# Token pieces of 512 and 256 for the key and query projections, and the first gates' ranking on GpSimd

### What is the reference?

```python
def _moe_ref(x, w_gate, wq, wk, wv, wo):
    B, S, D = x.shape                      # 2, 768, 320
    E, Hd, K = wq.shape[0], wq.shape[-1], 2   # 4 experts of 64
    logits = x @ w_gate
    topk = np.argpartition(-logits, K, axis=-1)[..., :K]
    sel = np.take_along_axis(logits, topk, axis=-1)
    sel = sel - sel.max(-1, keepdims=True)
    w = np.exp(sel)
    w /= w.sum(-1, keepdims=True) + 1e-09
    out = np.zeros((B, S, D), dtype=np.float32)
    for e in range(E):
        q, k, v = x @ wq[e], x @ wk[e], x @ wv[e]
        scores = scale * (q @ k.transpose(0, 2, 1))
        scores = np.where(causal, -1000000000.0, scores)
        scores = scores - scores.max(-1, keepdims=True)
        a = np.exp(scores)
        a /= a.sum(-1, keepdims=True) + 1e-09
        ye = a @ v @ wo[e]
        for kk in range(K):
            out += (topk[:, :, kk] == e)[..., None] * w[:, :, kk:kk + 1] * ye
    return out

def reference(**kwargs):
    x = _attn_ref(...)      # the recurrence
    x = _moe_ref(x, ...)    # the experts
    return _moe2_ref(x, ...)  # the mixer
```

### What does the change do?

The two token pieces of every key and query projection become 0 to 511 and 512 to 767 in place of two of 384. The gates of batch 0 are computed in a new way: VectorE compares and subtracts (`first_tops`), GpSimd does nine small operations from the tie product to the sum (`first_gates`), and VectorE takes the reciprocal and the last product (`first_norm`). The scores of unit 0 wait on a new semaphore `lead_ok`, raised after the remainder of the first expert of each piece, and the wait for both experts moves to unit 1. The second load of the gates' input (`fi`) is issued behind the first tile's keys and queries, and there are 13 warm-up products in place of 10. The declarations of `rhalf`, `ghalf` and the semaphores are left out of the diff.

```diff
@@ -32,7 +32,7 @@
 HD = 40
 HD1 = HD + 1
 BLK = HALF + HD
-WARM_UP = 10
+WARM_UP = 13
 NEG = -1.0e30
 AFLOOR = -104.0
 
...
@@ -250,7 +252,10 @@
         freed = {s: sem("freed_" + s) for s in slot_names}
 
 
-        QJ = S // 2
+        Q_COLS = (slice(0, 512), slice(512, S))
+
+        def q_wide(j):
+            return Q_COLS[j].stop - Q_COLS[j].start
 
         def qk_steps(f):
 
...
@@ -506,7 +513,7 @@
         piece_in = [sem(f"piece_in{r}") for r in range(RW)]
         late_in = [sem(f"late_in{r}") for r in range(RW)]
         fin_out = [sem(f"fin_out{r}") for r in range(NG)]
-        GSTEPS = 13
+        RANKED, SUMMED, TOPS, RANKS, NORMS = 5, 9, 4, 8, 5
 
         NCONST = 4
         NPADS = 2 * RA + RC
@@ -591,7 +598,6 @@
         @block.sync
         def _(sp):
             sp.dma_start(fi[:, :, 0:P], fi_gates[:, :, 0:P]).then_inc(gates_in, 16)
-            sp.dma_start(fi[:, :, P:2 * P], fi_gates[:, :, P:2 * P]).then_inc(gates_more, 16)
 
             def load_qk(t):
                 r = t % RA
@@ -618,6 +624,8 @@
 
             for t in range(NT):
                 load_qk(t)
+                if t == 0:
+                    sp.dma_start(fi[:, :, P:2 * P], fi_gates[:, :, P:2 * P]).then_inc(gates_more, 16)
                 if t == 1:
                     sp.dma_start(fi[:, :, 2 * P:S], fi_gates[:, :, 2 * P:S]).then_inc(gates_rest, 16)
                 load_kv(t)
@@ -777,7 +785,7 @@
             def k_other(key, n, r):
 
                 j = key[4]
-                cols = slice(j * QJ, (j + 1) * QJ)
+                cols = Q_COLS[j]
                 if r:
                     after_read(pool, key)
                 else:
@@ -789,6 +797,32 @@
             for n, key in enumerate((k0, k1)):
                 for r in range(2):
                     k_other(key, n, r)
+            def first_gates():
+
+                pool.wait_ge(gstep, 3)
+                eq, gt = [a[:, :, :, :].rearrange("p n e j -> p n (e j)") for a in (cmp_eq, cmp_gt)]
+                nc.gpsimd.tensor_tensor(eq, eq, tie[:, :, :].rearrange("p e j -> p (e j)").unsqueeze(1)
+                                        .to_broadcast([P, CHUNKS, E * E]), ALU.mult).then_inc(rank_ok, 1)
+                pool.wait_ge(rank_ok, 1)
+                nc.gpsimd.tensor_tensor(gt, gt, eq, ALU.add).then_inc(rank_ok, 1)
+                pool.wait_ge(rank_ok, 2)
+                nc.gpsimd.tensor_tensor(rhalf[:, :, :, :], cmp_gt[:, :, :, 0:2], cmp_gt[:, :, :, 2:4], ALU.add)\
+                    .then_inc(rank_ok, 1)
+                pool.wait_ge(rank_ok, 3)
+                nc.gpsimd.tensor_tensor(rank[:, :, :], rhalf[:, :, :, 0], rhalf[:, :, :, 1], ALU.add).then_inc(rank_ok, 1)
+                pool.wait_ge(rank_ok, 4)
+                nc.gpsimd.tensor_scalar(rank[:, :, :], rank[:, :, :], 1.5, None, ALU.is_lt).then_inc(rank_ok, 1)
+                pool.wait_ge(rank_ok, RANKED)
+                pool.wait_ge(gexp_ok, 1)
+                nc.gpsimd.tensor_tensor(gexp[:, :, :], gexp[:, :, :], rank[:, :, :], ALU.mult).then_inc(rank_ok, 1)
+                pool.wait_ge(rank_ok, 6)
+                nc.gpsimd.tensor_tensor(ghalf[:, :, :], gexp[:, :, 0:2], gexp[:, :, 2:4], ALU.add).then_inc(rank_ok, 1)
+                pool.wait_ge(rank_ok, 7)
+                nc.gpsimd.tensor_tensor(gsum[:, :], ghalf[:, :, 0], ghalf[:, :, 1], ALU.add).then_inc(rank_ok, 1)
+                pool.wait_ge(rank_ok, 8)
+                nc.gpsimd.tensor_scalar(gsum[:, :], gsum[:, :], 1e-9, None, ALU.add).then_inc(rank_ok, 1)
+
+            first_gates()
             for j in range(N_FIRST, NPIECE):
                 piece_lo(j)
 
@@ -872,14 +906,14 @@
                 if key == k0:
                     early_free(act)
                 ps = wait_filled(act, key)
-                cols = slice(j * QJ, (j + 1) * QJ)
+                cols, wide = Q_COLS[j], q_wide(j)
                 for e in range(2):
                     x = 2 * p + e
                     own = slice(EH * e, EH * (e + 1))
                     if which == 0:
-                        last = nc.scalar.activation(qs[x][own, cols], ps[own, 0:QJ], ACT.Copy, scale=float(EH) ** -0.5)
+                        last = nc.scalar.activation(qs[x][own, cols], ps[own, 0:wide], ACT.Copy, scale=float(EH) ** -0.5)
                     else:
-                        last = nc.scalar.activation(ks[x][own, 0, cols], ps[own, 0:QJ], ACT.Copy)
+                        last = nc.scalar.activation(ks[x][own, 0, cols], ps[own, 0:wide], ACT.Copy)
                 last.then_inc(qk_hi_ok, 1)
 
             def v_evac(key):
@@ -947,7 +981,7 @@
             v_evac(v0[4])
 
             def gate_exp(b):
-                act.wait_ge(gstep, GSTEPS * b + 8)
+                act.wait_ge(gstep, TOPS + 2 + RANKS if b else TOPS)
                 nc.scalar.activation(gexp[:, :, :], gexp[:, :, :], ACT.Exp).then_inc(gexp_ok, 1)
 
             def softmax_exp(u_):
@@ -1241,16 +1275,18 @@
                 ps = wait_filled(dve, key)
                 qk_count[0] += 1
                 dve.wait_ge(qk_hi_ok, qk_count[0])
-                cols = slice(j * QJ, (j + 1) * QJ)
+                cols, wide = Q_COLS[j], q_wide(j)
                 for e in range(2):
                     x = 2 * p + e
                     own, other = slice(EH * e, EH * (e + 1)), slice(EH * (1 - e), EH * (2 - e))
                     if which == 0:
-                        last = nc.vector.scalar_tensor_tensor(qs[x][other, cols], ps[own, 0:QJ], float(EH) ** -0.5,
+                        last = nc.vector.scalar_tensor_tensor(qs[x][other, cols], ps[own, 0:wide], float(EH) ** -0.5,
                                                               as_f32(qs[x][own, cols]), ALU.mult, ALU.subtract)
                     else:
-                        last = nc.vector.tensor_tensor(ks[x][own, 1, cols], ps[own, 0:QJ], as_f32(ks[x][own, 0, cols]),
+                        last = nc.vector.tensor_tensor(ks[x][own, 1, cols], ps[own, 0:wide], as_f32(ks[x][own, 0, cols]),
                                                        ALU.subtract)
+                    if key in (k0, k1, q0, q1) and e == 0:
+                        last.then_inc(lead_ok, 1)
                 last.then_inc(free(key), 1)
 
             qk_count = [0]
@@ -1285,13 +1321,37 @@
             qk_lo(q1)
             xT_lo(L)
 
+            def first_tops():
+
+                lg = logit[:, 0:CHUNKS, :]
+                for key in v0:
+                    after_read(dve, key)
+                lj = lg.unsqueeze(2).to_broadcast([P, CHUNKS, E, E])
+                le = lg.unsqueeze(3).to_broadcast([P, CHUNKS, E, E])
+                nc.vector.tensor_reduce(lmax[:, :], lg, AX.X, ALU.max).then_inc(gstep, 1)
+                nc.vector.tensor_tensor(cmp_gt[:, :, :, :], lj, le, ALU.is_gt).then_inc(gstep, 1)
+                nc.vector.tensor_tensor(cmp_eq[:, :, :, :], lj, le, ALU.is_equal).then_inc(gstep, 1)
+                dve.wait_ge(gstep, 1)
+                nc.vector.tensor_tensor(gexp[:, :, :], lg, lmax[:, :].unsqueeze(2).to_broadcast([P, CHUNKS, E]),
+                                        ALU.subtract).then_inc(gstep, 1)
+
+            def first_norm():
+
+                dve.wait_ge(rank_ok, SUMMED)
+                nc.vector.reciprocal(gsum[:, :], gsum[:, :]).then_inc(gstep, 1)
+                dve.wait_ge(gstep, TOPS + 1)
+                nc.vector.tensor_tensor(gate[:, 0:CHUNKS, :], gexp[:, :, :],
+                                        gsum[:, :].unsqueeze(2).to_broadcast([P, CHUNKS, E]), ALU.mult)\
+                    .then_inc(gstep, 1)
+                dve.wait_ge(gstep, TOPS + 2)
+
             def gates_rank(b):
 
                 tiles = slice(b * CHUNKS, (b + 1) * CHUNKS)
                 lg = logit[:, tiles, :]
                 for key in v_steps(b):
                     after_read(dve, key)
-                base_ = GSTEPS * b
+                base_ = TOPS + 2
                 nc.vector.tensor_reduce(lmax[:, :], lg, AX.X, ALU.max).then_inc(gstep, 1)
                 lj = lg.unsqueeze(2).to_broadcast([P, CHUNKS, E, E])
                 le = lg.unsqueeze(3).to_broadcast([P, CHUNKS, E, E])
@@ -1327,7 +1387,7 @@
                 nc.vector.tensor_tensor(gate[:, tiles, :], gexp[:, :, :],
                                         gsum[:, :].unsqueeze(2).to_broadcast([P, CHUNKS, E]), ALU.mult)\
                     .then_inc(gstep, 1)
-                dve.wait_ge(gstep, base_ + GSTEPS)
+                dve.wait_ge(gstep, base_ + RANKS + NORMS)
 
             def softmax_max(u_):
                 ps = wait_filled(dve, ("att", u_))
@@ -1402,11 +1462,13 @@
 
             softmax_max(0)
             softmax_max(1)
-            gates_rank(0)
+            first_tops()
             for u_ in range(NU + 3):
                 if u_ == 1:
                     prT_evac(u_)
-                if u_ - 1 in GATES_AT:
+                if u_ == 1:
+                    first_norm()
+                if u_ - 1 in GATES_AT[1:]:
                     gates_norm(GATES_AT.index(u_ - 1))
```

(17 more changed lines are left out.)

### What did one profiled run look like?

The page is one execution under the profiler, slowest core; times in us unless marked ns, Lnnn a source line. Parts: engine busy times, 40 slices in busy tenths (PEclk is TensorE's granted clock), DMA queues, the critical chain, the costliest instruction groups (busy, mean ns, idle before and its releaser), DMA issues.

```text
span 343.1 us, 7543 instructions
## 1 busy us (share of the span) xinstructions
PE 335.4 (98%) x2894; PEld 300.8 (88%) x2894; DVE 195.9 (57%) x446; ACT 166.8 (49%) x380; POOL 67.8 (20%) x97
## 2 busy tenths in 40 slices
PE   7999999999899999999999999999999999999996
PEld 3788898898789889998899998899898998999986
DVE  7899999867987876879855365212123121231213
ACT  8676687566787775666865465321121211211110
POOL 3876444140122220000024533300000000000000
PEclk9999999999999999999999999999999999999999
DMA  5888644100311510320004333000002000020002
GB/s 138 274 257 261 205 125 120 49 0 2 92 49 47 139 48 2 77 63 2 2 23 112 90 80 114 1 2 0 0 2 76 2 0 0 2 76 2 0 0 76
DMA packets 12434, 22.38 MB, mean 65 GB/s; under 512 B 1424, under 2 KB 8784, under 8 KB 12400
## 3 DMA queue, kind: packets, MB, share of 16 engines
q1 hardware_dynamic: 12400, 21.92, 22.3%
HBM read 17.59 MB, written 1.97 MB: 57 GB/s over the span
## 4 chain that ended last, share of the span: by engine, by line
PE 85%; DVE 8%; ACT 3%; issue 2%; DMA 1%; SPq 1%; DVEq 0%; ACTq 0%
PE psS L1796 18%; PE psB L1491 18%; PE psBcell L1491 15%; PE psS L1685 4%; PE psS L1518 3%; PE psBcell L1545 3%; PE psBcell L1715 3%; PE psS L1491 2%; PE psBcell L1698 2%; PE psB L1698 2%; PE psB L1715 2%; PE psBcell L1536 2%; DVE negmax L1335 2%; PE psB L1567 1%; PE psB L1621 1%
## 5 line engine op out<-in xcount | busy, mean ns | idle before, releaser
L1796 PE MATMUL psS<-w_ch_hi,rT_lo 128*128 128x320 f32 x144 | 44.5, 309 | 0.0
L1796 PE MATMUL psS<-w_ch_lo,rT_hi 128*128 128x320 f32 x144 | 44.4, 309 | 0.0
L1796 PE MATMUL psS<-w_ch_hi,rT_hi 128*128 128x320 f32 x144 | 44.3, 308 | 0.0
L1478 DVE SCALAR_TENSOR_TENSOR rT_lo<-psBcell,rT_hi 128x512 fp32r<-128x512 f32 x18 | 12.4, 691 | 47.9 <-ACT rT_hi L1068 47.9
L1478 DVE SCALAR_TENSOR_TENSOR rT_lo<-psB,rT_hi 128x512 fp32r<-128x512 f32 x18 | 12.4, 691 | 47.3 <-ACT rT_hi L1068 47.3
L1068 ACT ACTIVATE rT_hi<-psB 128x512 fp32r<-128x512 f32 x18 | 10.8, 599 | 51.5 <-PE psB L1491 51.5
L961 ACT ACTIVATE pr<-psS,negmax 128x768 f32<-128x768 f32 (+5 forms) x48 | 30.0, 636 | 9.4 <-issue 6.5
L1068 ACT ACTIVATE rT_hi<-psBcell 128x512 fp32r<-128x512 f32 x18 | 10.8, 599 | 48.9 <-PE psBcell L1491 48.9
L663 POOL TENSOR_TENSOR w_ch_lo<-raw,w_ch_hi 128x640 fp32r<-128x640 f32 (+1 forms) x10 | 16.8, 1681 | 70.5 <-ACT w_ch_hi L803 70.5
L1335 DVE TENSOR_REDUCE negmax<-psS 128x1 f32<-128x768 f32 (+5 forms) x48 | 27.4, 614 | 2.2 <-PE psS L1688 2.2
L1796 PEld LDWEIGHTS psS<-w_ch_hi,rT_hi 128*128 128x128 f32 x144 | 27.0, 188 | 1.3
(11 more groups left out here) (327 smaller groups left out, 863.1 us busy)
## 6 DMA issues: line engine op xcount, KB each, us to landing
kq<-in_k_q SPq DMA_DIRECT2D x24, 160.0 KB
ks<-ks SPq DMA_DIRECT2D x6, 384.0 KB, 4.3
vone<-in_v SPq DMA_DIRECT2D x12, 164.0 KB, 5.0
knat<-in_kn SPq DMA_DIRECT2D x12, 160.0 KB, 3.6
sig<-in_og SPq DMA_DIRECT2D x6, 320.0 KB, 5.7
raw<-in_w_ch SPq DMA_DIRECT2D x6, 320.0 KB, 2.9
out_x<-fin SPq DMA_DIRECT2D x12, 160.0 KB, 1.9
raw<-in_w_tok SPq DMA_DIRECT2D x4, 384.0 KB, 3.3
```

The source lines that it names most:

```text
L1478: nc.vector.scalar_tensor_tensor(rT[t % RR][1][:, :], ps[:, :], 0.0, as_f32(rT[t % RR][0][:, :]), ALU.max, ALU.subtract).then_inc(free(key ...
L1796: last = nc.tensor.matmul(ps[:, 512 * (a % 2):512 * (a % 2) + D], lw, rw, start=(mm == 0 and j == 0), stop=(mm == CM - 1 and j == 2))
```

### How long did it take before?

| | before |
|---|---|
| median of 3 runs | 344.62 us (344.41 to 344.83) |
| profiled execution | 344.87 us, its span 343.1 us |
| TensorE busy | 335.4 us, 98% of the span |
| VectorE busy | 195.9 us, 57% |
| ScalarE busy | 166.8 us, 49% |
| GpSimd busy | 67.8 us, 20% |
| chain that ended last | PE 85%, DVE 8%, ACT 3%, issue 2%, DMA 1%, SPq 1% |

### Faster or slower?

Run time stayed within half a per cent, up by 0.48%.

The change made the kernel slower: 346.62 us median of 6 runs (346.34 to 346.94) against 344.58 us (344.35 to 344.83), a ratio of 1.0048 with a 95% interval of 1.0028 to 1.0068. The prediction was 343.5 us, with a range of 342.5 to 344.6 us.

A forecast was written before the change was run, and what follows sets the result against it. TensorE was taken to bound the kernel, so only its idle places counted: 0.3 (start) - 0.3 (first scores) + 1.1 (gates) = 1.1 us off 344.6. It predicted 343.5 us, range 342.5 to 344.6.

The forecast's parts named there:

- In the later phases the same columns are projected and I count nothing: In the phases after the first, the uneven pieces project the same columns, so no gain or loss was counted.
- The first scores: Before the first attention scores, the last query remainder ends some 0.3 us later despite the one-expert wait: a 0.3 us loss.
- The gates: In the first attention units, moving gate work to GpSimd removes TensorE's 0.9 us wait and small ones near it: 1.1 us gain.
- the way to slower that was feared: GpSimd's nine operations end after VectorE needs their sum, and 512-token pieces make VectorE delay the transposes: 345.6 us; slower 0.10.
- The start: At the kernel's start, the first keys and queries are issued 0.6 us earlier: 0.3 us gain, between 0.05 and 0.6.

### Why was the prediction wrong?

**The main cause.** The pieces of 512 and 256 tokens make the kernel slower by 2.7 us when they are the only change (347.32 against 344.65 us), and without them the rest of the change is a gain: 343.70 us with two pieces of 384. 2.15 us of the cost come from the pieces of the three later phases (346.62 us, and 344.47 us with 384 restored there alone), 0.77 us from those of the first.

**The step that failed: "In the later phases the same columns are projected and I count nothing".** The columns were counted right. In a pair of key products that was followed in both traces, TensorE took 1.49 + 1.49 us before; with 512 and 256 tokens it took 1.94 + 1.03 us, the same within 0.01 us. But for these phases the prediction looked at TensorE's work alone and not at how long a PSUM slot is held. The long piece is emptied by two engines in series, 1.20 us on ScalarE and 1.39 us on VectorE, against 0.98 and 1.12 us. TensorE's own work from the end of the first piece to the next use of its slot shrank at the same time. Before, it was 0.68 us of transposes, 1.01 us of scores and 1.49 us of the second piece, 3.18 us, and the slot was free 2.40 us after TensorE had gone on from the first product (109.60 - 107.20), 0.78 us in time. After, it is 0.68 + 1.01 + 1.03 = 2.72 us, and the slot is free after 2.89 us (110.60 - 107.71), 0.17 us late. The transposed copy, next on VectorE, is then late for the product with the values by 0.3 us. Between 100 and 165 us the profile lists no wait of TensorE before, and 1.9 us of them after. From the first attention scores to the end of the span the trace took 263.7 us with 384 restored in the later phases and 265.9 us with the uneven pieces; the listed waits of TensorE in that stretch differ by 2.0 of these 2.2 us.

**Order is not the cure.** With the short piece first in the later phases the kernel took 346.08 us, so 0.5 of the 2.15 us came back: those waits vanished, and the next unit's transposes waited 0.3 us for the slot of the 512 piece. With the transposed copy ahead of the long remainder on VectorE it took 346.64 us: the waits for the copy vanished, and one for a slot grew to 0.6 us. So the queue order mostly picks the instruction that waits, and most of the cost stays with the uneven split. Its two sides, the longer emptying and the shorter cover, were not taken apart by a run of their own.

**The first scores: right in kind, too small.** The prediction held that the wait for one expert frees nothing, as the slot is freed by both, and the trace shows the scores starting 0.15 us behind both experts' remainder (at 79.17 after 79.02 us). It priced the later end of the remainders at 0.3 us. With the uneven pieces in the first phase alone the cost was 0.77 us. TensorE's wait at the first scores is 0.6 us there against 0.2 us with pieces of 384, and the first query product, which the prediction did not look at, starts 0.2 us late there, as it needs the slot of the 512 keys. The remaining 0.2 us were not located.

**A gain in the traces that was not foreseen.** In the two traces with the old wait the first scores start 0.37 and 0.40 us after the remainder's end (78.73 after 78.36 us in the kernel before), and in six traces with the new one 0.14 to 0.16 us after it, some 0.2 us less. The times do not resolve so small a gain.

**The gates: right in direction, over-sized.** The prediction had 1.1 us. With pieces of 384 throughout, moving the gates brought some 0.8 us by medians (344.51 to 343.70 us), and in the traces of those two kernels 0.6 us between the first scores and the end. The wait for the scales' slot fell from 0.9 to 0.4 us and not to nothing, as VectorE first idles, 0.23 us for TensorE's transposes and 0.52 and 0.32 us for ScalarE's copies. The 1.5 us taken off VectorE were partly spent waiting for others. Of the way to slower that was feared, one half did not come: GpSimd's chain ended 2.8 us before its sum was taken. The other half did, as transposes wait 0.3 us for a slot behind VectorE's remainder of 512 keys, but it was priced only together with the first, at 345.6 us, and not seen for the later phases.

**The start: one step failed, and no gain is shown.** The prediction counted 0.3 us because the first keys and queries would be issued 0.6 us earlier. They were issued 0.18 us earlier (1.98 in place of 2.16 us), as the queue then waits 0.5 us for VectorE to clear their tile. The three added warm-up products also hold TensorE: in five of the six traces with thirteen the first scores wait for nothing else and start at 5.91 to 6.64 us, against 6.62 and 6.03 us in two traces with the old order and ten. The early start and the new wait together took 344.51 us. The kernel before had a median of 344.77 us beside it, but 344.57 us in the lower 11 of its 19 executions, and 344.58 us beside the whole change.

**The sizes in a row.** By medians of runs on several chips, from 344.58 us the start and the wait lead to 344.51, the gates to 343.70, the uneven pieces of the first phase to 344.47 and those of the later phases to 346.62 us.

**The long operation on VectorE.** The Trainium skill, in VectorE: DVE Perf Modes, section on the TRN2 errata, gives an fp32 addition of two tensors on VectorE (N + 151) / 0.96 ns. That is 0.69, 0.56 and 0.42 us for 512, 384 and 256 elements by its formula, and the remainders, which read one operand from PSUM, agree: 1.39, 1.12 and 0.86 us for two. Two pieces of 384 take 1.12 + 1.12 us and the uneven pair 1.39 + 0.86 us, 0.01 us apart, so an uneven split saves nothing in sum and only moves time to one side. In Perfetto Trace Analysis, section Matmuls, the Trainium skill advises larger products where possible, and that independent ones rotate through PSUM banks so that emptying one overlaps the next. In this case the larger product saved TensorE nothing (1.03 + 1.94 against 1.49 + 1.49 us), and the slots still rotated, but the overlap was no longer long enough.

### What carries over to other kernels?

Where one engine fills PSUM slots in rotation and others empty them, price a change of tile size by two times and not by the work: how long a slot is held (all emptying steps in series), and how much work the filling engine has until it needs that slot again. An uneven split lengthens the hold of one slot and can shorten the cover beside it, here from 0.78 us of spare time to 0.17 us of lateness. Before a wait on a weaker condition is counted, look whether another wait in the same place, here the claim of the slot, implies the strong one. And before a transfer is counted as earlier, look what else its issue waits for, here the clearing of its tile.

### What did the runs show of the hardware?

- Waits that are already met are not free in TensorE's queue. In the old order two more waits stand behind the one on the last query piece (`k_first` and the claim of the slot), and the first scores started 0.37 and 0.40 us after the event. In the new one the claim is itself the last to be met, and they started 0.14 to 0.16 us after it in six traces. That gives an estimate of 0.1 us for each of the two. The waits ahead of the last one cost nothing visible: with the pieces alone TensorE had been idle for 0.4 us when the event came, and the gap was no shorter. No run changed the number of waits alone.
- The warm-up products do not take a fixed time. Ten took 4.45 us in the trace of the kernel before and 3.64 us in that of the kernel with the pieces alone, and thirteen took 4.41 us after and 4.98 to 5.73 us in the five other traces. They start 0.43 us apart, which for 512 columns is the lower clock level of 1.2 GHz, and towards the end closer in some traces (from 3.9 us on in the trace after, and not at all in the one before). The view lists the granted clock as 1.00 throughout, so the step is read from the spacing. The prediction's estimate that three more would end near 6.6 us if none ran faster fits one trace, where they ended at 6.71 us; in the trace after they ended at 5.39 us.
- Landing of the first transfer moved by 0.6 us between executions with the same order of issue (first scores at 6.62 and at 6.03 us), so a gain of that size at the start can't be read from single traces.
